# The second layer's output product in matmuls of 256 columns instead of 512

**Profile.** How to read it: one execution, slowest core, us unless ns; L and a number is a source line. 1 busy time by engine, 2 the same in 40 slices (tenths; PEclk the granted TensorE clock), 3 DMA queues, 4 the chain that set the end, 5 groups by cost and what they waited for, 6 DMA issues and landing times.

```text
span 877.7 us, 12047 instructions
## 1 busy us (share of the span) xinstructions
PE 864.7 (99%) x5010; PEld 810.8 (92%) x5010; DVE 391.4 (45%) x732; ACT 292.1 (33%) x476; POOL 15.6 (2%) x17
## 2 busy tenths in 40 slices
PE   6999999999999999999999999999999999999998
PEld 5899999999999999999999999999999999999997
DVE  6567344434434433443455543444444443343433
ACT  3754233323323422332334333223333332232322
POOL 4200000000000000000000000000000000000000
PEclk9999999999999999999999999999999999999999
DMA  8443011111111111121234010010010010100000
GB/s 227 157 133 108 13 65 45 37 60 37 37 49 37 37 37 60 37 85 73 96 120 167 1 37 35 2 37 28 9 37 8 29 36 1 37 1 1 37 1 37
DMA packets 28406, 45.87 MB, mean 52 GB/s; under 512 B 2496, under 2 KB 11712, under 8 KB 28352
## 3 DMA queue, kind: packets, MB, share of 16 engines
q1 hardware_dynamic: 27392, 44.44, 15.8%
q10 hardware_dynamic: 960, 0.66, 0.4%
HBM read 35.65 MB, written 9.44 MB: 51 GB/s over the span
## 4 chain that ended last, share of the span: by engine, by line
PE 96%; DVE 2%; DMA 1%; ACT 1%; issue 0%; ACTq 0%; DVEq 0%
PE y_ps L341 46%; PE h_ps L318 15%; PE h_ps L316 15%; PE h_ps L317 15%; PE so_ps L298 2%; PE so_ps L269 2%; DMA y_sb<-k_blocks 1%; PE pt_ps L287 1%; DVE gate_sb L592 0%; DVE row L585 0%; DVE row L587 0%; PE y_ps L269 0%; DVE gate_sb L578 0%; ACT L508 0%; DVE row L576 0%
## 5 line engine op out<-in xcount | busy, mean ns | idle before, releaser
L316 PE MATMUL h_ps<-x_hi,w_hi 128*128 128x384 f32 x768 | 257.7, 335 | 0.9 <-DVE x_lo L614 0.9
L318 PE MATMUL h_ps<-x_hi,w_lo 128*128 128x384 f32 x768 | 257.9, 336 | 0.0
L317 PE MATMUL h_ps<-x_lo,w_hi 128*128 128x384 f32 x768 | 257.2, 335 | 0.0
L316 PEld LDWEIGHTS h_ps<-x_hi,w_hi 128*128 128x128 f32 x768 | 144.3, 188 | 5.3 <-DVE x_lo L614 1.1
L317 PEld LDWEIGHTS h_ps<-x_lo,w_hi 128*128 128x128 f32 x768 | 144.2, 188 | 4.1
L648 DVE TENSOR_SCALAR gate_sb<-h_ps 128x384 f32<-128x384 f32 x96 | 53.5, 558 | 203.8 <-PE h_ps L318 203.8
L318 PEld LDWEIGHTS h_ps<-x_hi,w_lo 128*128 128x128 f32 x768 | 144.1, 188 | 0.0
L341 PE MATMUL y_ps<-g_hi,w_hi 128*128 128x384 f32 x384 | 133.1, 347 | 0.0
L466 ACT ACTIVATE gate_sb<-h_ps 128x384 f32<-128x384 f32 x96 | 47.2, 492 | 254.9 <-PE h_ps L318 254.6
L341 PE MATMUL y_ps<-g_hi,w_lo 128*128 128x384 f32 x384 | 128.7, 335 | 0.0
L341 PE MATMUL y_ps<-g_lo,w_hi 128*128 128x384 f32 x384 | 128.3, 334 | 0.0
(11 more groups left out here) (89 smaller groups left out, 589.6 us busy)
## 6 DMA issues: line engine op xcount, KB each, us to landing
w_raw<-w_in SPq DMA_DIRECT2D x32, 256.0 KB, 2.9
w_raw<-w_out SPq DMA_DIRECT2D x32, 256.0 KB, 3.1
scratch<-y_sb SPq DMA_DIRECT2D x6, 768.0 KB, 3.2
att_in<-scratch SPq DMA_DIRECT2D x6, 768.0 KB, 4.9
att_in<-q_blocks SPq DMA_DIRECT2D x16, 256.0 KB, 2.9
att_in<-v_blocks SPq DMA_DIRECT2D x16, 256.0 KB, 2.7
att_in<-k_blocks SPq DMA_DIRECT2D x31, 128.0 KB, 3.2
out<-y_sb SPq DMA_DIRECT2D x5, 768.0 KB, 3.6
```

Source lines behind the costliest of these rows:

```text
L316: pe.matmul(bank, a_hi, b_hi, start=(k == 0), stop=False)
L317: pe.matmul(bank, a_hi, b_lo, start=False, stop=False)
L318: mm = pe.matmul(bank, a_lo, b_hi, start=False, stop=(k == KD - 1))
```

**Starting point.**

- time, median of 3: 879.3 us
- time of the profiled execution: 879.51 us
- span of the profiled execution: 877.7 us
- granted TensorE clock, mean: 0.998
- PE busy: 864.7 us (99%), 5010 matmuls
- PEld (weight loads) busy: 810.8 us (92%), 5010 loads
- DVE busy / ACT busy: 391.4 us (45%) / 292.1 us (33%)
- chain that ended last: PE 96%, DVE 2%, DMA 1%, ACT 1%

**Computes.**

```python
x = attention(q, k, v)                       # 2304 x 512
h = x @ moe_w_in;  g = h * tanh(softplus(h)); x = g @ moe_w_out
h = x @ moe2_w_in
g = where(h >= 1, h, where(h <= -1, 0, (h + 1) ** 2 / 4))
return g @ moe2_w_out
```

**Patch.** In the second layer each matmul of 512 columns becomes two of 256 that write the two halves of the same bank: for each group of tokens, first the three passes of the left half, then the three of the right half, each with its weight load. The flag that starts a bank's accumulation stands on the first matmul of the bank alone. The first layer is as before.

```diff
                     else:
-                        bank = y_ps[:, i, :]
-                        wh, wl = w_hi[:, s, D:2 * D], w_lo[:, s, D:2 * D]
                         th, tl = gh[:, P * i:P * i + P], gl[:, P * i:P * i + P]
-                        passes = ((th, wh), (th, wl), (tl, wh))
+                        for cols in range(0, D, D // 2):
+                            bank = y_ps[:, i, cols:cols + D // 2]
+                            wh, wl = (w[:, s, D + cols:D + cols + D // 2] for w in (w_hi, w_lo))
+                            for n, (a, b) in enumerate(((th, wh), (th, wl), (tl, wh))):
+
+                                mm = pe.matmul(bank, a, b, start=(s == 0 and n == 0 and cols == 0),
+                                               stop=(s == CHUNKS - 1 and n == 2), skip_group_check=True)
+                        passes = ()
                     for n, (a, b) in enumerate(passes):
                         mm = pe.matmul(bank, a, b, start=(s == 0 and n == 0), stop=(s == CHUNKS - 1 and n == 2))
```

**After the run.** The kernel needs nearly the same time, 0.45% more.

The kernel after takes 883.12 us (median of 5 runs, 882.87 to 883.79) against 879.0 us (5 runs): a ratio of 1.0045, 95% interval 1.0031 to 1.006. The change costs 4.1 us. The profiled execution took 883.25 us, with a span of 881.5 us against 877.7 us.

What follows compares the result with a forecast made beforehand. TensorE was taken to bound the second layer; 864 pairs at 15 ns more each add 13 us to 879.0 us, giving 892 us, with 884 to 905 as the range.

Steps and rivals of the forecast that it cites:

- TensorE bounds the second layer, and nothing is taken off the path: Second layer: its chain of waits is only matmuls at full clock; the change moves no data elsewhere and adds no wait.
- A column costs 0.43 ns and some 15 ns of a matmul are fixed: Second layer's matmuls: read from 231 ns at 512 columns and 175 ns at 384; 256 columns take 122 to 124 ns.
- A pair of 256 columns takes 246 ns against 231 for one of 512: Second layer's second product: each split matmul costs 15 ns more, times 864, 13 us, all on the path setting the end.
- The first product was taken as untouched: Second layer's twelve 384-column matmuls per chunk, about 2.10 us, 175 ns each; the forecast's sum holds no term for them.
- A full load sets 112 ns and is just hidden behind 256 columns: Weight loads of 128 columns start 112 ns apart, close below 123 ns, so just hidden; a pitch of 130 would give 904 us.
- The strongest way to the other side: Split matmuls: the fixed 15 ns shrink, pitch 112 ns, a pair 224 ns, kernel near 873 us; faster had chance 0.10.

Runs made afterwards that it cites:

- the kernel with 128-column matmuls: The change carried on: four matmuls of 128 columns per bank, each with its own full weight load, instead of two of 256; 1065.37 us in one run.
- the first paired order: Kernel before with two second products, then two first products, in the second layer (47 pairs of chunks), same instructions; 878.6 us, ratio 1.000.

**Why the prediction was right about the direction and wrong about the size.**

The kernel got slower by 4.1 us (879.0 to 883.12); 13 us were forecast.

The main cause of the slowdown is the fixed share of a matmul. Where nothing disturbs them, matmuls of 256, 384 and 512 columns start 120, 173.3 and 226.6 ns apart: the columns at 2.4 GHz (the granted clock was full in the second layer) plus 13.3 ns. The change makes 864 more of them: 864 x 13.3 ns = 11.5 us, all on TensorE, which waits for nothing there.

What the forecast did not see is that 6.9 us of this come back. After a change of their width the matmuls start at uneven distances for a while, called settling here, and what that costs depends on the two widths. Before, each chunk goes from 384 to 512 columns and back; the nine matmuls of 512 take 2081 ns where undisturbed ones would take 2040, and the first six of 384 after them 1066 instead of 1040. Over the second layer that is 6.24 us more than columns and fixed shares. Going from 384 to 256 and back, the same sum is -0.63 us. So the change adds 11.5 us and saves 6.9; that leaves 4.7 us in the second layer by the traces. In the two profiled executions that layer began 0.9 us earlier after the change, and their spans differ by 3.8 us; the medians of five runs differ by 4.1 (2.7 to 5.3 by the interval of the ratio).

That the width change does this was tested. With the gate's operations cut to 64 of 384 columns (the rest left out), the time and the pattern stayed (878.79 against 878.66 us), so it is not the gate's work on VectorE and ScalarE. With the 512-column matmuls cut to 384 in 15 of 16 chunks (the last output columns left out there), nearly all starts in those chunks were 173.3 ns apart and the kernel took 830.5 us, where 836 would have left the pattern in place; there the gate worked in full. With the 512-column matmuls kept, all work done, and two second products run before two first ones in 39 pairs of chunks, which leaves 55 stretches of 512 columns in the layer instead of 94, the kernel took 875.98 against 879.36 us, a ratio of 0.9963 (0.9949 to 0.9976). A first order of that kind gained nothing (878.6 us): it won 3.0 us of the pattern and lost 3.0 us to new waits, 2.3 of them at tile starts, where TensorE came too early to output banks that were not yet emptied.

The forecast, step by step:

- TensorE bounds the second layer, and nothing is taken off the path: right. No wait appeared, and the distances between matmuls hold the whole difference.
- A column costs 0.43 ns and some 15 ns of a matmul are fixed, so 256 columns take 122 to 124 ns: the step that failed. The 15 ns do not follow from the two distances they are said to come from. 231 and 175 ns differ by 56 ns for 128 columns, 0.4375 ns a column; 512 columns then take 224 ns and leave 7 ns, not 15, and 256 columns take 119 ns. (The sum as written, 0.43 x 256 + 15, is 125 and not 122 to 124.) Measured: 119.3 ns as the average of 256-column matmuls. Done right, the same reading would have forecast about 6 us for the split, or 7.2 us with the averages of the trace, 231.2 and 175.5 ns: 885 to 886 us, still above the 883.12 measured.
- A pair of 256 columns takes 246 ns against 231 for one of 512, 15 ns more, times 864, 13 us: failed with it. A pair takes 238.5 ns, so the second product grew by 0.07 us a chunk and not by 0.14; over the layer that is 6.5 us.
- The first product was taken as untouched, so its share of the change was put at nothing. Its twelve matmuls of 384 columns take 2.09 us a chunk after the change and 2.11 before, 1.8 us less over the layer, although neither their code nor their operands changed: what they follow did. 6.5 less 1.8 is the 4.7 us again.
- That the forecast's 15 ns lie near the measured fixed share of 13.3 is luck, as they come out of no row. That the line done right would meet the 119.3 so well is partly luck too: both averages hold the settling, 4.6 and 2.2 ns a matmul, which makes the column too dear (0.4375 for 0.4167 ns) and the fixed share too small (7 for 13.3 ns), and at 256 columns the two errors nearly cancel.
- A full load sets 112 ns and is just hidden behind 256 columns: right. With 128 columns a matmul takes 110 ns instead of 66.7 and the kernel 1065 us.
- The strongest way to the other side, 112 ns per matmul of 256 columns, did not come: the fixed share stays at 256 columns.

The Trainium skill's page "TensorE: Matmul & The Clock Gate", in the section "LDWEIGHTS (loading the stationary operand)", gives a load its columns divided by 1.2 GHz, so 107 ns for 128 columns, an estimate. The 111 ns between loads in the kernel with 128-column matmuls lie 4 ns above it.

The same page of the Trainium skill, in "Back-to-back issue gap", gives an isolated matmul its columns divided by 2.4 GHz plus 2.5 ns. Here each matmul brings its own load of float32r weights, and the measured fixed share is 13.3 ns; no matmul without a load of its own was run, and for this kernel the measurement decides.

**What to carry to other kernels.**

Splitting a matmul costs its fixed share again (13.3 ns here, for float32r with one load per matmul), so on a bound TensorE wide is better. At 128 columns the load, and no longer the columns, set the distance here: 110 ns where columns and fixed share make 66.7. When a price is read as a straight line through two points, put the line back into the points: 0.4375 x 512 + 15 is 239 and not 231. Read the fixed share from a stretch of equal matmuls in the trace, and keep what a loop of alternating widths takes beyond it as a term of its own: the fixed share alone would have given 11.5 us here, and 6.9 of them came back through that term. Where two widths alternate, try to run longer stretches of one width, but look in the chain of waits for what the new order makes TensorE wait for.

**What the runs showed of the hardware.**

After a change of matmul width, TensorE's starts follow a fixed pattern before they become even, the same to 1 ns in each chunk. After 512 columns, the first six matmuls of 384 take 171, 175, 177, 185, 176 and 182 ns and then 173.3; after most of attention's 128-column matmuls in the first layer nearly the same numbers appear. After 384 columns, nine of 512 take 224 to 236 ns and then 226.6; seven of 256 take 117 to 121, a little less than the 120 they settle at. A change of width is not the only thing that sets it off. In the kernel with the first paired order, a 512-column matmul came 0.14 us late, at 479.7 us, because it waited for the gate; the width did not change there, and the starts after it were again 229, 234, 235, 225, 230, 236, 229 and 232 ns apart. What in TensorE does this was not found out: in steady running it went with the width and not with the operands, the banks or the gate's work on the other engines, and the runs show no more than that.
